# Earlier q and k loads, the last two gates ahead of step 2, and the partition maximum behind the weights, in a one-core attention and expert kernel

## What was changed

It has three parts.

1. SP issues the load of q and k of tile i + 4 behind the wait for the scores of tile i, ahead of v of tile i.
2. Gates 2 and 3 move from behind step 1 to the front of its down half, their transposes into the down half of step 1, gates 4 and 5 from the middle of step 2 to a place between steps 1 and 2. The copies on ScalarE and the sums on VectorE move with them.
3. GpSimd forms the low parts of the second group's weights first, then the partition maximum. Its negation on VectorE moves from step 2 to step 3, the exponent from step 3 to step 4.

```diff
-            for i in range(DEPTH, TILES):
-                load_qk(i)
-                load_v(i)
+            for i in range(TILES):
+                if i + DEPTH < TILES:
+                    load_qk(i + DEPTH)
+                if i >= DEPTH:
+                    load_v(i)
...
-            w1_sums(1, 2, "relu")
+            convert(1, 2, "relu")
             pool.wait_ge(part_max_done, 1)
             nc.gpsimd.partition_all_reduce(all_max, part_max, P, bass.bass_isa.ReduceOp.max).then_inc(all_max_done, 1)
-            w1_lows(1)
-            w2_lows(1)
...
                 if b in (2, 3):
                     pe.wait_ge(logits_done, b - 1)
-                    pe.wait_ge(acc_done, 8 + b)
                 if b in (4, 5):
-                    pe.wait_ge(logits_done, b - 1)
+                    pe.wait_ge(acc_done, 6 + b)
                     x_split(2, M5)
                     x_split(2, M4)
                     x_split(2, M2)
...
-            step(1, 0, 1, "first", x_new=1, rounds=ROUND_OF[1], ahead=round_begin(1), after=round_end(1),
-                 before_close=lambda: pe.wait_ge(logits_done, 2))
-            gate_of(2)
-            gate_of(3)
+            def gates_1():
+                gate_turn(2)
+                gate_turn(3)
+                pe.wait_ge(logits_done, 4)
+
+            step(1, 0, 1, "first", x_new=1, rounds=ROUND_OF[1], ahead=round_begin(1), after=round_end(1), before_close=gates_1)
+            gate_of(4)
+            gate_of(5)
...
-                relu_step(n, after=route_exp if n == PAIRS else none)
+                relu_step(n, after=route_exp if n == FIRST_BALANCE else none)
...
-            low(1, H22, "first")
             logits_of(0)
             logits_of(1)
+            low(1, H22, "first")
             low(1, H21, "first")
+            logits_of(2)
+            logits_of(3)
             x_sums(2, (M5, M6))
```

More of the change, by code:

```diff
@@ L687, in after @@
                         gate_of(1)
-                    if n == 1 and s == M4:
+                    if n == 1 and s == M7:
                         gate_turn(0)
                         gate_turn(1)
+                    if n == 1 and s == M4:
+                        gate_of(2)
+                        gate_of(3)
                 return after
             step(0, 0, 0, "first", x_new=0, rounds=ROUND_OF[0], ahead=round_begin(0), after=round_end(0))
-            step(1, 0, 1, "first", x_new=1, rounds=ROUND_OF[1], ahead=round_begin(1), after=round_end(1),
-                 before_close=lambda: pe.wait_ge(logits_done, 2))
-            gate_of(2)
-            gate_of(3)
+            def gates_1():
[5 more added lines that the diff above has]
+            gate_of(5)
             def gates_2(s):
                 if s == M5:
[L701 to L706, removed]
                     gate_turn(4)
@@ L974, in _ @@
             high(1, H21, "first")
+            gate_copy(2)
+            gate_copy(3)
             for s in X_ORDER[2]:
                 x_high(2, s)
[L977 to L986, removed]
+            gate_copy(4)
+            gate_copy(5)
+            relu_step(2)
             convert(1, 2)
             def route_exp(where):
-                if where == "fork12":
+                if where == "fork11":
                     act.wait_ge(neg_max_done, 1)
@@ L1288, in logits_2 @@
                     x_low(2, M7)
-                    logits_of(2)
-                    logits_of(3)
-                if where == "low21":
                     logits_of(4)
@@ L1295, in logits_2 @@
                     nc.vector.tensor_reduce(part_max, logits_flat, AX_X, ALU.max).then_inc(part_max_done, 1)
-                if where == "add5":
-                    dve.wait_ge(all_max_done, 1)
-                    nc.vector.tensor_scalar(neg_max, all_max, -1.0, None, ALU.mult).then_inc(neg_max_done, 1)
             relu_step(2, 2, "first", after=logits_2)
@@ L1304, in balance_at @@
                 def balance_at(where, it=it):
+                    if it == -1 and where == "add5":
+                        dve.wait_ge(all_max_done, 1)
+                        nc.vector.tensor_scalar(neg_max, all_max, -1.0, None, ALU.mult).then_inc(neg_max_done, 1)
                     if 0 <= it < SINKHORN_STEPS:
```

## What the kernel has to compute

```python
scores = scale * np.matmul(q_c, k_c.transpose(0, 1, 2, 4, 3))
attn = np.exp(scores - np.max(scores, axis=-1, keepdims=True))
attn = attn / (np.sum(attn, axis=-1, keepdims=True) + 1e-09)
x = np.matmul(attn, v_c)            # then reshaped to 2304 tokens x 512
logits = x @ w_gate
P = np.exp(logits - logits.max())   # the maximum over all of logits
for _ in range(8):
    P /= P.sum(1, keepdims=True) + 1e-09
    P /= P.sum(0, keepdims=True) + 1e-09
    P *= N / E
out += P[:, e:e + 1] * (np.maximum(x @ w1[e], 0.0) @ w2[e])      # for e in range(8)
h = out @ w_in
return np.where(h > 0.0, h, np.exp(np.minimum(h, 0.0)) - 1.0) @ w_out
```

## Baseline

| | |
|---|---|
| median of 3 runs | 2017.72 us (2016.07 to 2021.27) |
| the profiled execution | 2017.2 us, its span 2015.3 us |
| TensorE busy | 1950.8 us, 97% of the span |
| TensorE weight loads | 1756.7 us, 87% |
| VectorE, ScalarE, GpSimd busy | 1110.2, 717.3, 536.3 us |
| chain that ended last | TensorE 91% |

### Profiler output for the unedited kernel

How to read it: one execution, slowest core, us unless ns; L and a number is a source line. 1 busy time by engine, 2 the same in 40 slices (tenths; PEclk the granted TensorE clock), 3 DMA queues, 4 the chain that set the end, 5 groups by cost and what they waited for, 6 DMA issues and landing times.

```text
span 2015.3 us, 31518 instructions
## 1 busy us (share of the span) xinstructions
PE 1950.8 (97%) x10738; PEld 1756.7 (87%) x10738; DVE 1110.2 (55%) x1839; ACT 717.3 (36%) x1516; POOL 536.3 (27%) x604
## 2 busy tenths in 40 slices
PE   4798999999999999999999999999999989999999
PEld 3687998999899989998999889988999868899888
DVE  3664665555554555455545554555555576656666
ACT  2452332332223322333233223322233455555554
POOL 3541226222222222222222222222222352222220
PEclk8898999999999999999999999999999999999999
DMA  4310000000000000000000000000000000000002
GB/s 157 127 43 21 21 22 22 31 31 21 21 21 21 21 21 21 21 21 21 31 29 23 21 21 21 21 21 21 21 21 21 21 21 22 21 21 21 21 21 94
DMA packets 19865, 61.39 MB, mean 30 GB/s; under 512 B 2672, under 2 KB 2672, under 8 KB 19824
## 3 DMA queue, kind: packets, MB, share of 16 engines
q1 hardware_dynamic: 19824, 60.84, 8.6%
HBM read 56.12 MB, written 4.72 MB: 30 GB/s over the span
## 4 chain that ended last, share of the span: by engine, by line
PE 91%; issue 3%; DVE 2%; DMA 1%; POOL 1%; ACT 1%; SPq 0%; POOLq 0%; DVEq 0%
PE first_banks L512 36%; PE bank L512 6%; PE bank L529 5%; PE bank L530 5%; PE bank L534 5%; PE bank L542 5%; PE bank L544 5%; PE bank L543 5%; PE last_banks L542 3%; PE last_banks L544 3%; PE last_banks L543 3%; PE last_banks L529 3%; PE last_banks L530 3%; PE last_banks L534 3%; DMA qk<-in_q_k 1%
## 5 line engine op out<-in xcount | busy, mean ns | idle before, releaser
L512 PE MATMUL first_banks<-x_hi,w_hi 128*128 128x384 f32 x1440 | 488.7, 339 | 22.1 <-POOL w_lo L351 9.0
L512 PE MATMUL first_banks<-x_hi,w_lo 128*128 128x384 f32 x1440 | 486.2, 338 | 0.0
L512 PE MATMUL first_banks<-x_lo,w_hi 128*128 128x384 f32 x1440 | 484.8, 337 | 0.0
L808 ACT ACTIVATE h_raw<-first_banks 128x384 f32<-128x384 f32 x360 | 176.6, 491 | 742.5 <-PE first_banks L512 740.8
L1113 DVE TENSOR_TENSOR h_raw<-first_banks,h_raw 128x384 f32<-128x384 f32 x240 | 133.7, 557 | 388.0 <-PE first_banks L512 387.3
L329 POOL TENSOR_TENSOR w_sum<-raw 128x256 f32<-128x256 f32 x40 | 29.6, 741 | 1119.5 <-PE first_banks L512 1105.8
L1131 DVE SCALAR_TENSOR_TENSOR acc<-bank,route,acc 128x512 f32<-128x512 f32 x336 | 240.1, 751 | 124.5 <-PE bank L544 124.5
L512 PEld LDWEIGHTS first_banks<-x_hi,w_hi 128*128 128x128 f32 x1440 | 271.9, 189 | 33.1 <-issue 16.3
L512 PEld LDWEIGHTS first_banks<-x_lo,w_hi 128*128 128x128 f32 x1440 | 271.8, 189 | 5.6
L512 PEld LDWEIGHTS first_banks<-x_hi,w_lo 128*128 128x128 f32 x1440 | 271.4, 188 | 0.0
L817 ACT ACTIVATE h_hi<-h_raw 128x384 fp32r<-128x384 f32 x288 | 151.2, 526 | 206.4 <-DVE h_raw L1113 206.2
(11 more groups left out here) (112 smaller groups left out, 3008.4 us busy)
## 6 DMA issues: line engine op xcount, KB each, us to landing
raw<-in_w_up SPq DMA_DIRECT2D x40, 512.0 KB, 3.2
raw<-in_w_down SPq DMA_DIRECT2D x40, 512.0 KB, 3.2
qk<-in_q_k SPq DMA_DIRECT2D x18, 512.0 KB, 3.6
v_rows<-in_v SPq DMA_DIRECT2D x18, 256.0 KB, 2.7
out<-acc SPq DMA_DIRECT2D x18, 256.0 KB, 2.0
gate_w<-in_w_gate SPq DMA_DIRECT2D x1, 16.0 KB, 2.5
```

Source lines behind the costliest of these rows:

```text
L512: mm = nc.tensor.matmul(up_ps[s], w[:, s, kk, :], xs[:, s, kk, :], start=first and s in (M1, M2, M5), stop=kk == 1 and w is w1_lo, skip_gr ...
L808: nc.scalar.activation(h_raw[:, to[0], to[1], :], src, ACT.Copy).then_inc(fork_done, 1)
```

## Measured

Change in run time: -1.4%.

The changed kernel takes 1988.68 us (median of 4 runs, 1988.26 to 1989.29), the kernel before 2017.29 us beside it. The ratio is 0.9855, 95% interval 0.9838 to 0.9872: faster by 28.6 us, where 33.0 had been forecast. The profiled execution took 1988.42 us, its span is 1986.5 us; the difference of the two spans is 28.8 us.

The account below looks back on a forecast made before the run. TensorE was taken as the bound, waiting for q and k and `w_lo` in the first 200 us. Terms 27.4 + 3.5 + 1.9 - 10.9 + 11.1 = 33.0 us led from 2017.2 to 1984.2 us, range 1978 to 1990.

Parts of the forecast that it names:

- 1a, the tile loop: Tiles 4 to 8: early q and k loads cut the ring of waits, round 9 starts at 30.2, gain 27.4 us.
- upper bound: Tiles 4 to 8: gain 28.5 us if the clock is up for four tiles and only TensorE's 2.3 counts.
- 1b, the rounds of step 0: From the scores of round 9 to M4: 27.5 us for 31.0, gain 3.5, bounds 2.0 and 6.
- The walk: Step 0's rounds, engine by engine: starts at 30.2, 35.0, 38.4, 43.5, 46.9 and 51.7, M4 at 57.7.
- 1c, round 17: Round 17: the 1.93 us wait for q and k, behind v of tile 16, goes; gain 1.9 us.
- Part 2, the gates: Steps 1 and 2: moved gates delay VectorE's sums and the low parts for gate 4; net cost 10.9 us.
- Parts 2 and 3 pay in full: Rival at gate 4: x sums get through early enough, the 10.9 us are not paid, 1973.3 us; chance 0.08.
- Part 3, the maximum: Steps 2 to 3: the wait for `w_lo` and the half clock after it go, gain 9.0 + 2.1 = 11.1 us.
- The sum: Whole kernel: the terms add to a gain of 33.0 us; moved gates and maximum together give 0.2 of it.

Follow-up runs that it names:

- runs with low parts first: GpSimd makes each low part of x in step 0 ahead of the next tile's division: changed kernel 1981.26 us; with the gates also left where they were, 1971.04 us.
- gates and maximum alone: The changed kernel with the old order of the loads, keeping the moved gates and the moved maximum: 2015.20 us.
- before with low parts first: The kernel before with only GpSimd's order turned round, each low part of step 0 ahead of the next tile's division: 2012.75 us.
- x sums first: The changed kernel with VectorE making the four x sums of the third pair ahead of logits 2 and 3: 1977.70 us.

## Review

### Why the prediction was right, and where it was wrong

**1a, the tile loop: right.** 27.4 forecast, 27.6 in the trace; the period of 2.5 us was met. (Its upper bound is a slip: with four tiles at 2.3 us it comes to 28.2, not 28.5.)

**1b, the rounds of step 0: the step that failed.** 3.5 us were forecast, and 31.0 against 31.1 measured; with that, M4 and the down half of step 0 lost 1.45 us (10.77 for 9.32) to a lower clock, 5.1 us less than forecast in all. The step reads "I walked the rounds engine by engine at these durations". Forecast from one round's scores to the next, and to M4, were 4.8, 3.4, 5.1, 3.4, 4.8 and 6.0 us; measured are 4.66, 4.22, 7.72, 3.50, 5.02 and 6.00. So round 9 gave its 2 us back as forecast (6.83 to 4.66), and 3.4 of the 3.6 us that are missing lie in rounds 10 and 11: 0.8 where the scores of tile 11 wait for VectorE's softmax, 2.6 at M5. The walk named the right queue, GpSimd, but missed what that queue, being in order, makes of one late row sum: the wait of 3.05 us at M5 and the half clock behind it. Which durations it used for the x sums and divisions the prediction doesn't say; in the trace before, the x sums of round 9 took 0.96, and in the one after, the first took 2.48. The runs with low parts first show that the order alone removes the waits while the slow operations stay. Whether faster operations in the old order would have done so too was not tested.

**1c, round 17:** 1.9 forecast; from step 1 to gate 0 it is 14.23 us for 16.66, so 2.4. The size owes something to one trace: the two runs with the old loads but other changes (gates and maximum alone, before with low parts first) show no wait for q and k in round 17, and take 14.98 and 15.26 us there.

**Part 2, the gates: right in mechanism, near in size, and partly by luck.** 10.9 forecast; 10.7 by the medians, 9.1 from gate 0 to step 4. In its terms, forecast and measured: TensorE held by the logits 0.8 and 0.8, by the adds 1.7 and 1.3, idle ahead of gate 4 6.9 and 4.4. Of the half clock 2.1 stood in the forecast; 1.8 are in gates 4 and 5 (4.58 against 2.77), and 1.8 more lay ahead of the idle stretch: the 18 matmuls of the second half of step 1's down half take 6.0 us beside their wait, for 4.2 in the run with x sums first. The idle stretch was put 2.5 too high and the half clock 1.5 too low, and the two errors partly cancel. "Parts 2 and 3 pay in full" was a rival at 0.08; the run with x sums first, two lines moved on VectorE, is what it describes.

**Part 3, the maximum: right.** 11.1 forecast, 11.2 and 11.5 measured.

**The sum.** From gate 0 to step 4 parts 2 and 3 give 67.11 - 65.10 = 2.0 for 0.2; so at step 4 the changed kernel is 30.4 us ahead. 1.6 of them go again by the end: from step 4 to the end of the span it is 1835.3 us in the changed kernel and 1833.7 in the one before. The traces show where. Late in the kernel, some 1435 us behind the start of step 4, TensorE waits 1.8 us for a low part of h, first in the changed kernel, then in the one before:

```profile
1586.21 0.50 PE L542 MATMUL bank<-w_hi,h_hi 128*128 128x512 f32 x1 [1.78 <-DVE h_lo L1115]
...
1588.60 0.63 PE L542 MATMUL bank<-w_hi,h_hi 128*128 128x512 f32 x1
```

```profile
1616.51 0.50 PE L542 MATMUL bank<-w_hi,h_hi 128*128 128x512 f32 x1 [1.79 <-DVE h_lo L1118]
...
1618.44 0.39 PE L544 MATMUL bank<-w_hi,h_lo 128*128 128x512 f32 x1
```

Behind the same wait the changed kernel works at half clock for some 3 us (0.66 granted over 5 us) and the one before stays at full (1.00): from the first row shown to the eleventh matmul it takes 3.98 us for 2.38, which is the 1.6. Over all fourteen traces it divides them: five keep the clock there and take 1833.2 to 1833.7 us from step 4 to the end, nine lose it and take 1834.1 to 1835.3. The three with the exponent of the logits in step 3 all keep it, but so do two of the eleven with it in step 4, so the moved exponent alone does not decide it; what does is not shown. Times of two versions can differ by this much for this reason alone, so a price read from a stretch ahead of it (9.1 for part 2) is the firmer one.

### What to carry to other kernels

When a load stops being the last to arrive, look at every in-order queue behind it for work that is ready but stands behind work that is needed later; one order turned round on GpSimd was worth 7 us here, and taking a single item off that queue about 1, which the times hardly tell from nothing. A step that is moved ahead costs what its old place had hidden: gates 2 and 3, M1 and M5 had covered the chain of x sums, high parts and low parts ahead of gate 4, and either to leave them there or to start the chain earlier gives some 11 us by the medians. And try the parts of a change one by one, since this one would have been kept as a success with a loss of 10.7 us in it.

### What the runs showed of the hardware that had not been expected

An x sum on VectorE takes 0.95 us alone, and up to 2.48 and 2.61 beside a low part on GpSimd. A division on GpSimd takes 1.65 to 1.76 us where it lies beside an x sum on VectorE, and 1.04 beside VectorE's row maximum (37.52 us in the changed kernel): not all work on VectorE slows it. TensorE's full clock fell to half (0.50 in the window 44 to 46 us) some 0.6 us after work had begun again behind an idle wait of 3.05 us, not in it. A wait of 1.8 us late in the kernel was followed by half clock in nine traces and by full clock in five; the half clock cost the changed kernel 1.6 us. The window from 16 to 20 us shows a granted clock of 1.00 while the scores in it take the 1.13 us of half clock: in these traces the durations tell the clock there, and not that column.
